# Rows scaled before they are sorted by expert, zero fills behind the tokens, and the decay on another engine

**Profile.** One profiled execution on the slowest core, in us unless ns is written; L12 is line 12 of the kernel. 1 busy time (PEld: TensorE's weight loads), 2 busy tenths in 40 slices (PEclk: granted clock), 3 DMA queues, 4 the chain that ended last, 5 costly groups with the idle time before them and its releaser, 6 DMA issues.

```text
span 922.8 us, 15994 instructions
## 1 busy us (share of the span) xinstructions
PE 852.6 (92%) x6056; PEld 771.7 (84%) x6056; DVE 362.8 (39%) x646; ACT 249.6 (27%) x457; POOL 276.7 (30%) x209
## 2 busy tenths in 40 slices
PE   7788898969889889889999999999999999999996
PEld 6677797869789789789978888888888888888885
DVE  7777979733442542542122222222222231232221
ACT  1212221113432432434343321222222122122211
POOL 5567857403443443544534110010001001001001
PEclk9987989979999999999999999999999999999999
DMA  9896645253443443344512000000000000000000
GB/s 187 220 225 147 141 104 116 82 127 92 114 121 101 117 118 101 116 114 119 154 52 52 1 35 0 1 21 14 0 0 34 0 0 34 0 0 34 1 1 35
DMA packets 138888, 67.66 MB, mean 73 GB/s; under 512 B 86232, under 2 KB 136536, under 8 KB 138840
## 3 DMA queue, kind: packets, MB, share of 16 engines
q1 hardware_dynamic: 135768, 57.34, 25.3%
q0 software_dynamic: 3072, 9.65, 2.7%
HBM read 51.97 MB, written 15.00 MB: 73 GB/s over the span
## 4 chain that ended last, share of the span: by engine, by line
PE 60%; issue 13%; POOL 7%; DVE 5%; DMA 2%; ACT 0%; POOLq 0%; SPq 0%; DVEq 0%; ACTq 0%
PE bank L1127 18%; PE bank L1129 18%; PE bank L1128 18%; POOL w_lo L513 7%; DMA xg<-x_sorted 1%; PE bank L1081 1%; PE bank L1102 1%; DVE xs L815 1%; PE bank L1071 1%; DVE attn L636 1%; PE bank L1135 0%; DVE x_out L661 0%; PE bank L1007 0%; PE bank L1039 0%; DMA token_at<-xg 0%
## 5 line engine op out<-in xcount | busy, mean ns | idle before, releaser
L513 POOL TENSOR_TENSOR w_lo<-raw,w_hi 128x768 fp32r<-128x768 f32 x64 | 117.4, 1838 | 156.5 <-ACT w_hi L902 155.7
L870 DVE TENSOR_TENSOR act<-silu,bank 128x512 f32<-128x512 f32 x72 | 49.5, 688 | 287.3 <-PE bank L1129 276.7
L565 POOL DMA_INDIRECT out_dram<-o_out,sorted_token x24 | 23.5, 980 | 380.1 <-ACT o_out L986 374.6
L1128 PE MATMUL bank<-bT,f_hi_late 128*128 (+1 forms) x288 | 112.8, 392 | 0.0
L1129 PE MATMUL bank<-bT,f_lo_late 128*128 (+1 forms) x288 | 112.8, 392 | 0.0
L1127 PE MATMUL bank<-bT,f_hi_late 128*128 (+1 forms) x288 | 112.1, 389 | 0.0
L1127 PE MATMUL bank<-h_hi,w_hi 128*128 128x416 f32 x192 | 73.2, 381 | 21.6 <-ACT y_all L940 21.6
L978 ACT ACTIVATE silu<-bank 128x512 f32<-128x512 f32 x72 | 43.1, 598 | 175.5 <-PE bank L1129 175.5
L980 ACT CAST act_hi<-act 128x512 fp32r<-128x512 f32 x72 | 44.7, 621 | 157.4 <-DVE act L870 157.4
L825 DVE SCALAR_TENSOR_TENSOR h_lo<-bank,h_hi 128x416 fp32r<-128x416 f32 x64 | 37.8, 591 | 100.5 <-ACT h_hi L934 100.5
L1128 PE MATMUL bank<-h_lo,w_hi 128*128 128x416 f32 x192 | 70.7, 368 | 0.0
(11 more groups left out here) (164 smaller groups left out, 1667.7 us busy)
## 6 DMA issues: line engine op xcount, KB each, us to landing
raw<-in_moe_w_dram SPq DMA_DIRECT2D x128, 192.0 KB, 2.5
x_sorted<-zeros SPq DMA_DIRECT2D x8, 651.6 KB
xg<-x_sorted SPq DMA_DIRECT2D x8, 651.6 KB
k_in<-in_k_dram SPq DMA_DIRECT2D x24, 192.0 KB, 3.3
r_in<-in_r_dram SPq DMA_DIRECT2D x24, 192.0 KB, 3.9
v_in<-in_v_dram SPq DMA_DIRECT2D x24, 192.0 KB, 4.1
raw<-in_moe_w_gate_dram SPq DMA_DIRECT2D x12, 192.0 KB, 2.5
raw<-in_moe_w_val_dram SPq DMA_DIRECT2D x12, 192.0 KB, 2.7
```

The costliest lines, as they stand in the source:

```text
L513: pool.tensor_tensor(w_lo[:, f, :], raw[:, f % RAW, 0:WC], w_hi[:, f, :].bitcast(F32), ALU.subtract).then_inc(w_split, 1)
L565: pool.indirect_dma_start(out[:, :], bass.IndirectOffsetOnAxis(sorted_token[:, m * BT + t:m * BT + t + 1].bitcast(U32), 0), o_out[:, t, :] ...
L870: dve.tensor_tensor(act[:, par, :], silu[:, par, :], bank[1][:], ALU.mult).then_inc(act_made, 1)
L1128: pe.matmul(ps, a_hi, b_lo_, start=False, stop=False)
```

**Starting point.**

| | us |
|---|---|
| median of 3 runs | 932.42 (932.32 to 932.51) |
| the profiled execution's own time | 924.97 |
| its span | 922.8 |
| TensorE busy | 852.6 (92%) |
| VectorE busy | 362.8 (39%) |
| ScalarE busy | 249.6 (27%) |
| GpSimd busy | 276.7 (30%) |

**Task.**

```python
# attention: B, H, S, D = 4, 8, 768, 48
for t in range(S):
    cur = einsum('bhd,bhe->bhde', u * kt, vt)            # the bonus of the own token
    y[:, :, t] = einsum('bhd,bhde->bhe', rt, state + cur)
    state = w * state + einsum('bhd,bhe->bhde', kt, vt)  # the decay
# x: (3072, 384), one row for each token
logits = x @ w_gate                                      # 8 experts
e_idx = argmax(logits, axis=1)
probs = softmax(logits)                                  # sum + 1e-9 as divisor
gate_w = probs[arange(N), e_idx]
eom = sigmoid(x @ w_output_gate)                         # (3072, 8)
for e in range(8):
    mask = e_idx == e
    h = maximum(x[mask] @ w1[e], 0)                      # 384 -> 1024
    out[mask] = gate_w[mask] * eom[mask, e] * (h @ w2[e])
# the block behind it: 384 -> 1536 -> 384
g = out @ w_gate2
result = (g * sigmoid(g) * (out @ w_val)) @ w_out
```

**Change tried.**

- The softmax, the output gate and the row's factor are computed in attention, for each group of steps (`give_shares` on VectorE, `exps` and `scale_rows` on ScalarE), and each row is multiplied by its factor before its store. The scaling inside the experts' stage is gone, and a stored row has 385 values in place of 401. The logits stay in a tile of their own.
- One of the eight zero fills stays at its place in attention. The other seven go out within the experts' stage, one for each window, each just behind the last token of that window's expert. The regions are longer by one window for that, and the tables get one more entry, `window_end`.
- In each step VectorE writes the finished rows before it chooses experts for a group, save in the last step. The placing, with `give_shares` ahead of it, now comes before the finished rows.
- The decay of the state goes from one VectorE multiply by a table to four ScalarE activations with a factor for each partition.
- The stores of some groups are spread over other steps.

```diff
...
     WP, WT = 104, 4
     W = WP * WT
-    REGION = N
+    REGION = N + W
     GROUPS = [(B * c, B) for c in range(CH - 1)] + [(STEPS - B, B // 2), (STEPS - B // 2, B // 2)]
-    ROW = DM + 2 * E + 1
+    ROW = DM + 1
     WINDOWS = N // W + E
     WINP = 16
     assert WINDOWS <= WINP and W <= 512 and W % 2 == 0
...
...
+        region(pair_at)
+        zeros = here("zeros", [P, ROW], F32)
...
...
         CHOOSE_AFTER, RANK_AFTER = 2, 3
-        STORE_AFTER = {}
-        for first, n in GROUPS:
-            for i in range(first, first + n):
-                STORE_AFTER.setdefault(min(i + 2 * B, STEPS - 1), []).append(i)
-
-        SCALE_AT = (2, 3)
+        SCALE_IN, STORE_AFTER = {}, {}
+        for first, n in GROUPS[:CH - 1]:
+            for b in range(n):
+                step = min(first + n + RANK_AFTER + b // (1 if first < 2 * B else 2), STEPS - 1)
+                if first + n + RANK_AFTER == STEPS - 1:
+                    step = STEPS - 1
+                SCALE_IN.setdefault(step, []).append(first + b)
+                STORE_AFTER.setdefault(min(step + 1, STEPS - 1), []).append(first + b)
+        for i in range(STEPS - B, STEPS):
+            STORE_AFTER[STEPS - 1].append(i)
+
+        def group_of(i):
+            return next(g for g, (first, n) in enumerate(GROUPS) if i < first + n)
+
         TURN_AT = (4, 5, 6)
         COPY_AT = (5, 6, 7)
         SPLIT_LAG = 3
...
                              w2[bass.ds(e, 1), f * P:(f + 1) * P, :].rearrange("o p n -> p (o n)")
                              ).then_inc(raw_in[f % RAW], 16)
-            def fill(e):
-                sp.dma_start(x_sorted[e * REGION:e * REGION + W, :].rearrange("(t p) n -> p t n", p=WP),
+            def fill(row):
+                sp.dma_start(x_sorted[bass.ds(row, W), :].rearrange("(t p) n -> p t n", p=WP),
                              zeros[0:WP, :].unsqueeze(1).to_broadcast([WP, WT, ROW])).then_inc(filled, 16)
             for b in range(1, B):
...
                     sp.wait_ge(bonus_done, i + 1)
                     sp.wait_ge(y_mm, i + 1)
                     load_qkv(c, b)
-                    if c == 1:
-                        for e in range(E // B * b, E // B * (b + 1)):
-                            fill(e)
+                    if c == 1 and b == 0:
+                        fill(0)
                     if c == 2:
                         sp.wait_ge(w_split, b + 1)
                         load_chunk(0, RAW + b)
...
             def put_window(j):
                 put_tokens(j, sp.value_load(window_col[0:1, bass.ds(j, 1)], min_val=0, max_val=N))
+            def fill_behind(j):
+                fill(sp.value_load(window_end[0:1, bass.ds(j, 1)], min_val=0, max_val=E * REGION - W))
+
             def next_rows(j):
                 row = sp.value_load(window_row[0:1, bass.ds(j, 1)], min_val=0, max_val=E * REGION - W)
-                scaled_due, put_due = sp.to_reg(WT * j), sp.to_reg(16 * j)
-                sp.wait_ge(xs_made, scaled_due)
+                turned_due, put_due, filled_due = sp.to_reg(KC * j), sp.to_reg(16 * j), sp.to_reg(16 * j + 16)
+                sp.wait_ge(xs_turned, turned_due)
+                sp.wait_ge(filled, filled_due)
                 sp.wait_ge(tokens_put, put_due)
                 load_rows(row)
             sp.wait_ge(x_stored, 16 * STEPS)
             load_rows(0)
+            put_tokens(0, 0)
+            fill_behind(1)
             e = expert_of(1)
             for f in range(RAW):
                 sp.wait_ge(w_split, RAW + f + 1)
                 load_chunk(e, f)
-            put_tokens(0, 0)
             next_rows(1)
             with sp.Fori(1, end, 1) as j:
+                fill_behind(j + 1)
                 e = expert_of(j)
                 for f in range(RAW, FC1):
                     sp.wait_ge(w_split, FC1 * j + (f - RAW + 1))
...
                     lo_chunk(0, LO_AT.index(i))
             def store_rows(i):
-                pool.wait_ge(slots_made, next(g for g, (first, n) in enumerate(GROUPS) if i < first + n) + 1)
+                pool.wait_ge(slots_made, group_of(i) + 1)
+                pool.wait_ge(x_scaled, i + 1)
                 pool.indirect_dma_start(x_sorted[:, :], bass.IndirectOffsetOnAxis(slot_i[:, i:i + 1].bitcast(U32), 0),
                                         x_rows(i), None, bounds_check=E * REGION - 1,
                                         oob_is_err=False).then_inc(x_stored, 16)
...
             pool.wait_ge(u_in, 16)
             for i in range(STEPS):
                 attention_step(i)
-                if i == 2 * B - 1:
-                    pool.wait_ge(filled, 16 * E)
+                if i == B:
+                    pool.wait_ge(filled, 16)
                 for n in STORE_AFTER.get(i, ()):
                     store_rows(n)
...
                     delta = bank[5][:, 0:DM].rearrange("p (q n) -> p q n", q=PAIRS)
                     dve.wait_ge(state_mm, i + 1)
                     if c:
+                        dve.wait_ge(state_done, PAIRS * (i - B + 1))
                         dve.tensor_tensor(state[:, b, :, :], delta, state[:, b, :, :], ALU.add).then_inc(state_added, 1)
-                        dve.wait_ge(state_added, i + 1)
-                        dve.tensor_tensor(state[:, b, :, :], state[:, b, :, :], decay[:], ALU.mult).then_inc(state_done, 1)
                     else:
-                        dve.tensor_tensor(state[:, b, :, :], delta, decay[:], ALU.mult).then_inc(state_added, 1)
+                        dve.tensor_copy(state[:, b, :, :], delta).then_inc(state_added, 1)
             def attention_rows(i):
                 dve.wait_ge(y_mm, i + 1)
...
             def choose(g):
                 first, n = GROUPS[g]
-                gate_l = x_out[:, first:first + n, DM:DM + E]
+                gate_l = logits[:, first:first + n, 0:E]
                 dve.wait_ge(logit_copied, first + n)
                 done(dve.tensor_reduce(best[:, 0:n], gate_l, AX.X, ALU.max))
                 settle()
+                wait(dve, exps_made, 2 * g)
+                dve.tensor_tensor(shifted[:, 0:n, :], gate_l, best[:, 0:n].unsqueeze(2).to_broadcast([P, n, E]),
+                                  ALU.subtract).then_inc(shares_asked, 1)
                 done(dve.tensor_tensor(is_best[:, 0:n, :], gate_l, best[:, 0:n].unsqueeze(2).to_broadcast([P, n, E]),
                                        ALU.is_equal))
                 settle()
...
                 settle()
                 dve.tensor_copy(slot_i[:, first:first + n], slot_f[:, first:first + n]).then_inc(slots_made, 1)
+            def give_shares(g):
+
+                first, n = GROUPS[g]
+                dve.wait_ge(exps_made, 2 * g + 2)
+                done(dve.tensor_tensor(open_terms[:, 0:n, :], open_exp[:, 0:n, :],
+                                       chosen_by[n][:].rearrange("p e b -> p b e"), ALU.mult))
+                done(dve.tensor_reduce(soft_sum[:, 0:n], soft[:, 0:n, :], AX.X, ALU.add))
+                settle()
+                done(dve.tensor_reduce(open_sel[:, 0:n], open_terms[:, 0:n, :], AX.X, ALU.add))
+                done(dve.tensor_scalar(soft_sum1[:, 0:n], soft_sum[:, 0:n], 1e-9, None, ALU.add))
+                settle()
+                done(dve.scalar_tensor_tensor(share_den[:, 0:n], open_sel[:, 0:n], 1.0, soft_sum1[:, 0:n],
+                                              ALU.add, ALU.mult))
+                settle()
+                dve.reciprocal(share[:, first:first + n], share_den[:, 0:n]).then_inc(shares_made, 1)
+
             r_out(0)
             for i in range(STEPS):
                 attention_step(i)
                 if i == 0:
                     set_routing_up()
                 for g, (first, n) in enumerate(GROUPS):
+                    if i == first + n - 1 + RANK_AFTER:
+                        give_shares(g)
+                        place(g)
+                if i == STEPS - 1:
+                    choose(len(GROUPS) - 2)
+                attention_rows(i)
+                for g, (first, n) in enumerate(GROUPS[:CH - 1]):
                     if i == first + n - 1 + CHOOSE_AFTER:
                         choose(g)
-                attention_rows(i)
-                for g, (first, n) in enumerate(GROUPS):
-                    if i == first + n - 1 + RANK_AFTER:
-                        place(g)
+            give_shares(len(GROUPS) - 2)
             place(len(GROUPS) - 2)
             choose(len(GROUPS) - 1)
+            give_shares(len(GROUPS) - 1)
             place(len(GROUPS) - 1)
             dve.wait_ge(counts_mm, 1)
...
             of_windows(windows_before, windows_n[:, 0:E - 1])
             of_windows(rows_before, count[:, 0:E - 1])
             of_windows(latest, last_step[:])
+            of_windows(tokens_of, count_step[:])
+            done(dve.tensor_scalar(tokens_of[:], tokens_of[:], count[:, 0:1], None, ALU.add))
             done(dve.tensor_tensor(offset[:], window_f[:], windows_before[:], ALU.subtract))
```

(102 more changed lines are left out.)

**Forecast.** The prediction took TensorE to bound the experts' stage, though not everywhere, since it stood waiting for ScalarE's late copies. Terms: 932.4 - 32 (experts) - 8 and - 4 (attention) - 1 (between stages) = 887 us, range 870 to 902.

**Outcome.** Faster: a run takes 5.0% less time than it did.

| | before | after |
|---|---|---|
| median of 4 runs each, us | 932.46 (932.32 to 932.60) | 884.73 (883.90 to 885.43) |
| profiled execution, us | 924.97 | 883.90 |
| its span, us | 922.8 | 881.7 |
| last finished rows of attention start at | 173.41 | 167.20 |
| first up product starts at | 197.14 | 192.03 |

The ratio after to before is 0.9501, with a 95% interval of 0.9469 to 0.9533. The prediction was 887 us, with a range of 870 to 902. On three chips single runs of the kernel before lay between 923.4 and 939.4 us, and its profiled execution is at the low end: the two traces account for 41.1 us of the 47.7 us between the medians.

The account below looks back on a forecast made before the run.

Parts of the forecast that it names:

- a chain: Experts' stage, window's first step: ScalarE waits for shifted logits (63.8 us), copies outputs late; TensorE stands 21.6 us in six waits.
- The size of that term: Experts' stage: ScalarE's late output copies cost TensorE about 5.4 us per wait, six waits; 32 us taken off.
- The clock's share: Experts' stage: across a wait for copies, 76 matmuls took 19 us at clock 0.91, against 13.6 us at the full-clock rate.
- The rival: Experts' stage: one queue lands rows after the fourth step, TensorE waits 6 us more per window; about 940 us; slower: 0.03.
- The fills beside the products: Experts' stage: zero fills cost DMA time beside the products but lie early in each window; forecast at zero.
- VectorE's order and decay: Attention: choice of experts moves behind the finished rows, decay goes to ScalarE; TensorE's 10.6 us of waits shrink; 8 us off.
- The second ground: Attention: TensorE waited 6.6 us for keys behind the loads; seven zero fills leave the early loads; 4 us off.
- Between the stages: Between attention and experts: a short chain of scaling goes and longer tables come; 1 us off.

**Why the prediction was right, and where it missed.**

**The main cause.** The change gains because ScalarE no longer waits, in the first step of each expert window, for rows that haven't landed, ahead of the copies of old outputs that TensorE needs. The stage runs over eight windows of sorted rows, each with eight steps of an up and a down product. Six windows, the second to the seventh, have both such a wait and such copies. On TensorE they took 206.1 us before and 170.3 after: 36 of the 41 us between the two traces. The first window has the wait and all of the scaling, but no old outputs to copy, and took 26.1 us before and 26.0 after. So the scaling cost TensorE nothing there; its place in ScalarE's program did in the others.

Two runs show the same. A single wait for the load of the next window's rows, put back into the changed kernel with no work at all, took it from 885 to 918.4 us. Of the 33.6 us that its windows got longer, 25.0 lie in the six, 10.8 less than they took before, and 8.6 in the first, where the kernel before had no such loss. So this run proves the path, and the nearness of its size to the gain is in part chance. The other way round, the old kernel with every operation kept, and only the shift, exponentials and scaling of the next window moved from steps 0 to 3 to steps 3 and 4, went from 927.7 to 896.7 us, and its six windows from 206.1 to 176.3 us.

**How the wait reaches TensorE.** The prediction read it as a chain: rows land late, VectorE shifts their logits, ScalarE takes the exponential, and behind that in its program stand the copies of the old outputs, for which TensorE waits. The trace before shows it in one window: the exponential at 267.85 us after 7.42 us of idle time, the copies at 269.28, TensorE's next product at 269.83 after 3.22 us of idle time. Afterwards ScalarE idles 0.30 us ahead of the copies, and TensorE doesn't wait for them in any window. Of the 63.8 us that ScalarE waited for the shift, one wait of 15.0 us lies ahead of the first window, which the prediction didn't set apart; its sum doesn't use that figure.

**The size of that term.** The forecast was 32 us: 21.6 us of waits in six windows, and the lower clock after each, priced together at 5.4 us a window from two stretches of the trace. From the first up product to the last copy of an output the stage took 263.2 us before (197.14 to 460.3) and 227.2 us after (192.03 to 419.2), so 36.0 us. The clock's share was real: across such a wait 76 products took 19 us at a granted clock of 0.91, and now the stretch of 250 to 300 us holds 278 at 1.00. In the trace before, products that followed each other every 0.19 us ahead of a wait came every 0.35 us behind it, for some 3 us: the lower of the clock's two levels, 1.2 for 2.4 GHz. The 4 us above the forecast are in that price. It was taken from one wait of 3.22 us, the shortest of the six; the six windows lost 5.7 to 6.4 us, 6.0 in the mean.

**The rival.** The way to a slower kernel was that fill, token store and row load, waited for in turn in one queue, would make the rows land after the fourth step. They don't: one row load was issued at 222.01 us, its transposes started at 233.34, and TensorE waited once for a landing behind its first up product, 0.7 us. The price of this rival, about 940 us, doesn't follow from its own words: 6 us above the old stall in each of seven windows would be 42 us on top of 919, some 961 us. The fills beside the products cost nothing that shows, as forecast: with all fills back in attention the six windows took 170.3 us again.

**Attention.** The forecast was 12 us. 8 were for VectorE's order and decay, on the ground that TensorE would wait less than its 10.6 us for the finished rows, and 4 for the fills, on the ground of its 6.6 us of waits for scaled keys. The second ground held: those waits are gone. The first mostly did not. Up to the rows of the 22nd of 24 steps TensorE waited for finished rows 10.1 and 8.7 us in two traces of the old attention, and 9.7, 9.7 and 8.1 us in three of the changed one. Yet up to there the trace gained 12.0 us, from 164.26 to 152.22. Most of the gain is busy time of TensorE: 126 us at a mean granted clock of 0.89 in both old traces, 117 to 120 us at 0.91 to 0.95 in the three changed ones, for nearly the same products. So up to there the size of this term came out, but by another path; that the clock would rise here was in no term. Which change gave the clock back isn't shown.

Each part of the change did gain, as its undoing shows: in timed runs the fills back cost 4.1 us, the decay back 6.4, the old order 6.1. With the decay back TensorE's waits for finished rows were 15.8 us up to the same step. The three costs sum to 16.6 us, more than the 12 gained. Part of the difference should be the new shares, whose six small operations stand ahead of the rows; what they cost alone was argued from the program and not run.

The 12.0 us are also the top of a swing. A group's choice of experts stands in another step than before, and from the 18th to the 23rd step the gain is between 8.6 and 12.1 us. The 22nd step took 4.38 us where it took 6.32. The 23rd took 7.35 us where it took 4.66: VectorE was busy all through it, with the choice (152.70 to 155.33 us) and then the group's shares and placing (158.13 to 159.57 us) ahead of the rows. The 24th took 7.63 us where it took 4.49, so that at the end attention was only 6.2 us ahead (173.41 to 167.20). This last loss isn't shown to be the change's: the old kernel with only its scaling moved has the same attention program as before and took 6.88 us for that step.

**Between the stages.** The forecast was 1 us gained; 1.1 us were lost in the trace (23.7 us from the last rows to the first up product before, 24.8 after). The load and what follows it fell from 12.9 to 9.3 us, since the chain of maximum, exponential and scaling is gone. The tables grew from 4.4 to 5.8 us. The last ranking grew by 3.4 us, because TensorE came out of the late 24th step at half clock: in 168 to 172 us its granted clock was 0.50, and sixteen small transposes ahead of the last group's ranking took 3.78 us where they took 2.05. The step that was mis-sized is the ranking, which the prediction didn't look at.

**The sum.** 32, 12 and 1 us were forecast, 36.0, 6.2 and -1.1 us came in the traces. The misses nearly cancel: 45 us against 41.1. That the total came out so close is in part luck. The medians differ by 47.7 us, because timed runs of the old kernel are slower than its profiled execution (932.5 for 925.0 us). No trace shows what fills those 7 us. The timed runs on two other chips point to the clock: fourteen runs of the old kernel lay between 923.4 us, at a mean granted clock of 0.970, and 939.4 us, at 0.954, while eight of the changed kernel, four of them on one of these chips, lay between 883.9 and 885.7 us, at 0.972 to 0.979.

**What to carry to other kernels.**

Where engines run their programs in order, look at what stands behind a wait as much as at the wait: the wait ahead of an exponential of 0.23 us held up two copies and cost 36 us in six windows, and moving that exponential three steps back, with the scaling behind it, won 30 us of it in those windows without removing anything. Read the engine that ends the busiest engine's wait, and then what that one waited for itself. And small operations on a full engine are worth ordering: putting the results that the next engine waits for ahead of bookkeeping gained 6 us here with the same work. Don't look for such a gain in the waits alone: in attention as a whole they hardly changed, while TensorE's busy time fell by 6 to 9 us at a higher granted clock.

**What the runs showed of the hardware that was not expected.**

Tiny VectorE operations sometimes last as long as a GpSimd operation beside them. In the kernel after (start us, us):

```profile
74.45 1.81 POOL L531 TENSOR_TENSOR w_lo<-raw,w_hi 128x768 fp32r<-128x768 f32 x1
74.57 0.19 DVE L716 TENSOR_REDUCE best_rank<-ranked 128x4 f32<-128x32 f32 x1
74.79 1.51 DVE L719 TENSOR_TENSOR chosen<-best_rank,rank_w 128x32 f32<-128x32 f32 x1
...
81.44 1.81 POOL L531 TENSOR_TENSOR w_lo<-raw,w_hi 128x768 fp32r<-128x768 f32 x1
81.48 0.17 DVE L745 TENSOR_REDUCE soft_sum<-soft 128x4 f32<-128x32 f32 x1
...
81.80 1.48 DVE L748 TENSOR_SCALAR soft_sum<-soft_sum 128x4 f32<-128x4 f32 x1
```

The elementwise operations end within 0.05 us of GpSimd's subtraction (76.30 and 76.26, 83.28 and 83.25 us), and the reductions beside it take their usual 0.17 to 0.19 us. The decay fits this. In the kernel before it lasted 557 to 2211 ns on VectorE:

```profile
71.44 1.01 POOL L533 DMA_INDIRECT x_sorted<-x_out,slot_i  x1 [0.15 <-issue]
71.52 0.56 DVE L654 TENSOR_TENSOR state<-state,decay 128x384 f32<-128x384 f32 x1
...
76.86 1.01 POOL L522 TENSOR_TENSOR k_pad<-k_in,pow_k 128x384 f32<-128x384 f32 x1
77.04 2.21 DVE L654 TENSOR_TENSOR state<-state,decay 128x384 f32<-128x384 f32 x1
77.82 1.00 POOL L525 TENSOR_TENSOR ruk<-r_in,bonus_u 128x384 f32<-128x384 f32 x1
```

The shortest ran beside a store alone, and the three of 2.21 us each beside two elementwise operations of GpSimd in a row. On ScalarE each quarter took 357 to 380 ns. The Trainium skill, in "SBUF — State Buffer", section "Who interferes with whom", says that VectorE and GpSimd share a pair of ports that one of them holds for a whole instruction, while reductions and ScalarE stay out of it; the lines above agree with it.

TensorE also paused within its own run of small products. In the last attention step of the kernel after:

```profile
162.64 0.33 PE L1065 MATMUL bank<-router,a_xT 128*32 128x16 f32 x13
163.50 0.22 PE L1065 MATMUL bank<-router,a_xT 128*32 128x16 f32 x2 [0.53 <-issue]
164.22 0.27 PE L1065 MATMUL bank<-router,a_xT 128*32 128x16 f32 x5 [0.50 <-issue]
164.98 0.30 PE L1065 MATMUL bank<-router,a_xT 128*32 128x16 f32 x4 [0.49 <-issue]
```

The same 24 products take 0.38 us elsewhere, and no semaphore that the profile shows was waited for. VectorE and ScalarE, which wait for TensorE here, went on at 167.20 and 167.43 us, 1.9 us behind the end of the last of these products (165.28 us). Three such gaps, of 0.45 to 0.55 us, stand at this place in all seven later traces, and not in the one trace of the kernel before. Their cause wasn't looked for with a run and stays open.
